# GpSimd's round in the expert loop: landing and index copies first

## The diff under test

In the loop, `land_y(t - 2)` and `copy_idx(t - 1)` move from behind `write_h(t + 1)` to the head of the round. All else keeps its order.

```diff
             with pool.Fori(4, third_last) as t:
+                land_y(t - 2)
+                copy_idx(t - 1)
                 col = rows_col(t + 3)
                 keep_meta(t + 2)
                 fetch_rows(t + 3, col)
                 write_h(t + 1)
-                land_y(t - 2)
-                copy_idx(t - 1)
                 send_y(t - 1)
                 wait_read_h(t + 1)
                 read_h(pool, t + 1, h_in)
```

## What the kernel has to compute

```python
def _moe2_ref(x, w_gate, w1, w2):
    N, D = x.shape                      # 3072, 512
    logits = x @ w_gate                 # 8 experts
    expert_idx = np.argmax(logits, axis=1)
    probs = np.exp(logits - logits.max(-1, keepdims=True))
    probs /= probs.sum(-1, keepdims=True) + 1e-09
    gate_w = probs[np.arange(N), expert_idx]
    out = np.zeros((N, D), dtype=np.float32)
    for e in range(E):
        mask = expert_idx == e
        h = np.maximum(x[mask] @ w1[e], 0.0)      # 1024 wide
        out[mask] = gate_w[mask, None] * (h @ w2[e])
    return out
```

## Where the time went without the edit

| what | us |
|---|---|
| time before, median of 3 | 986.57 (986.27 to 990.11) |
| the profiled execution's own time | 994.53 |
| span of the profile | 992.3 |
| TensorE matmul, busy | 956.9 (96%) |
| VectorE, busy | 654.8 (66%) |
| ScalarE, busy | 584.9 (59%) |
| GpSimd, busy | 521.5 (53%) |

### Its profile

How to read it: one execution, slowest core, us unless ns; L and a number is a source line. 1 busy time by engine, 2 the same in 40 slices (tenths; PEclk the granted TensorE clock), 3 DMA queues, 4 the chain that set the end, 5 groups by cost and what they waited for, 6 DMA issues and landing times.

```text
span 992.3 us, 19325 instructions
## 1 busy us (share of the span) xinstructions
PE 956.9 (96%) x5728; PEld 772.6 (78%) x5729; DVE 654.8 (66%) x1138; ACT 584.9 (59%) x1300; POOL 521.5 (53%) x627
## 2 busy tenths in 40 slices
PE   7999999999999999999999999999997998989998
PEld 4787778888888888888888888887875877777876
DVE  3787788867876877687678778854554534637341
ACT  5998788767766767667767777832333323325221
POOL 2796354544554464446445645724555555556552
PEclk8999999999999999999999999999999999999999
DMA  7999614940891096039101211206777754753342
GB/s 279 364 401 372 240 43 141 359 139 1 268 363 49 17 357 220 0 128 343 38 0 36 84 41 43 75 26 189 229 222 228 230 166 146 224 169 127 127 138 100
DMA packets 69042, 166.74 MB, mean 168 GB/s; under 512 B 8503, under 2 KB 15287, under 8 KB 68992
## 3 DMA queue, kind: packets, MB, share of 16 engines
q1 hardware_dynamic: 52560, 121.16, 35.7%
q0 software_dynamic: 16128, 44.90, 14.4%
q10 hardware_dynamic: 304, 0.04, 0.0%
HBM read 81.43 MB, written 85.43 MB: 168 GB/s over the span
## 4 chain that ended last, share of the span: by engine, by line
PE 64%; issue 14%; DMA 10%; ACT 3%; POOL 3%; POOLq 2%; DVE 2%; SPq 0%; DVEq 0%; ACTq 0%
PE PS L747 25%; PE PS L584 25%; DMA h_by_quadrant<-h_sb 4%; DMA e_raw<-w_exp 3%; PE PS L629 3%; PE PS L619 3%; DMA qk<-qk_all 2%; PE PS L691 2%; PE PS L680 2%; PE PS L663 2%; PE PS L800 1%; POOLq L377 1%; PE PS L657 1%; ACT y_sb L1009 1%; ACT weights L927 1%
## 5 line engine op out<-in xcount | busy, mean ns | idle before, releaser
L584 PE MATMUL PS<-xs,weights 128*128 (+1 forms) x1152 | 280.8, 392 | 0.0
L1672 POOL TENSOR_TENSOR g_lo<-g_sb,g_hi 128x512 fp32r<-128x512 f32 x96 | 124.8, 1300 | 264.0 <-ACT g_hi L1062 264.0
L584 PEld LDWEIGHTS PS<-xs,weights 128*128 128x128 f32 x1152 | 213.7, 188 | 44.0
L747 PE MATMUL PS<-weights,g_hi 128*128 128x512 f32 x768 | 238.0, 391 | 1.5 <-POOL g_lo L1672 0.9
L747 PEld LDWEIGHTS PS<-weights,g_hi 128*128 128x128 f32 x768 | 143.1, 188 | 35.0 <-issue 3.1
L629 PE MATMUL PS<-weights,h_hi 128*128 (+1 forms) x432 | 139.5, 405 | 13.8 <-ACT y_sb L1009 13.6
L747 PE MATMUL PS<-weights,g_lo 128*128 128x512 f32 x384 | 149.5, 389 | 0.0
L1043 ACT ACTIVATE b_ln<-PS,cf 128x512 f32<-128x512 f32 x96 | 66.0, 687 | 131.0 <-PE PS L584 130.7
L619 PE MATMUL PS<-weights,xg_hi 128*128 (+1 forms) x400 | 125.9, 396 | 6.5 <-DVE xg_lo L1270 6.5
L1675 POOL TENSOR_TENSOR den<-den,b_r 128x512 f32<-128x512 f32 x96 | 127.9, 1332 | 3.6 <-ACT b_r L1070 3.3
L1339 DVE SCALAR_TENSOR_TENSOR den<-den,b_r 128x512 f32<-128x512 f32 x96 | 66.0, 688 | 76.6 <-POOL den L1675 76.6
(11 more groups left out here) (240 smaller groups left out, 1508.3 us busy)
## 6 DMA issues: line engine op xcount, KB each, us to landing
rows_by_expert<-pad_rows SPq DMA_DIRECT2D x16, 1799.0 KB, 21.4
e_raw<-w_exp SPq DMA_DIRECT2D x34, 512.0 KB, 4.4
qk<-qk_all SPq DMA_DIRECT2D x32, 420.0 KB, 6.1
rows_by_expert<-pad_rows SPq DMA_DIRECT2D x8, 1542.0 KB, 21.5
vw<-v_all SPq DMA_DIRECT2D x32, 384.0 KB, 6.0
h_by_quadrant<-h_sb POOLq DMA_DIRECT2D x23, 512.0 KB, 3.6
h_t<-h_by_quadrant POOLq DMA_DIRECT2D x92, 128.0 KB, 2.9
rows_by_expert<-pad_rows SPq DMA_DIRECT2D x8, 1285.0 KB, 18.6
```

Of the source, the lines that this page charges most:

```text
L584: last = pe.matmul(PS[:, H_BANK + f % 2, :], w[:, wp], rhs, start=k == 0, stop=k == 3 * KT - 1)
L747: last = pe.matmul(PS[:, ACC_BANK + s, :], gp[:, f % 2, s * P:(s + 1) * P], w[:, wp], start=f == 0 and k == 0, stop=f == FT - 1 and k == 2)
L1672: pool.tensor_tensor(g_lo[:, q], g_sb[:], g_hi[:, q].bitcast(F32), ALU.subtract).then_inc(g_lo_done, 1)
```

## Measured

Change in run time: +0.49%.

The changed kernel takes 991.56 us (median of 22 runs, 985.82 to 998.87), the kernel before 986.94 us (22 runs). The ratio is 1.0049, with a 95% interval of 1.0028 to 1.0071: about 4.8 us slower, by half a per cent, with an interval of 2.8 to 7.0 us.

A forecast was written before the change was run, and what follows sets the result against it. GpSimd's own round was taken to set the expert loop's pace. The terms +4.75 - 0.8 - 1.5 gave about +2.4 us, taken as 1.9 us since overlap may be larger: 988.5 us, range 983 to 993.

The forecast's parts named there:

- the later fetch of x: Rival from the experiments, expert loop: the loss comes from x being fetched 0.33 us later; no chance was given.
- GpSimd's round as what bounds the loop: Expert loop: GpSimd's own round sets the pace over 20 rounds, while TensorE has slack in most.
- The gain hidden a second time behind the landing of h: Between write and reads of h: landing 2.9 plus 0.81 us is 3.71 us, so the 1.64 us drain wait stays hidden.
- The gain of 0.1 us in each of about 8 light rounds: Between write and reads of h: 0.1 us gained per light round, entered in the sum as -0.8 us.
- The copies' cost of 0.25 us a round, 4.75 us in 19 rounds: Ahead of fetch and write: copies took 0.31 us, part may overlap register work, so 0.25 us a round is added.
- The landing of the send should cost nothing: Landing wait moved to the round's head: the send is 5 us old by then, so no cost.
- The 1.5 us gained at the end by an earlier start of TensorE: Once, at the end: TensorE no longer starts behind ScalarE's drain, put at 1.5 us, then runs without a stall.
- a larger overlap: Copies at the head: their overlap may be larger, so 1.9 us was taken instead of about 2.4 us.
- within 0.5%: Whole kernel: time within 0.5% of before, chance 0.68; faster by over 0.5% had 0.12, slower 0.20.
- The rival that the earlier send disturbs the write of h: Rival from the experiments: the send, 1.6 us earlier, disturbs the write of h and weight loads; no chance was given.

## Looking back

### Why the prediction was right

The main cause of the 4.8 us: the two copies and the landing wait ahead of them moved from a place where they ran for nothing, while the written h was landing, to the head of GpSimd's round, where the fetch of x and the write of h have to wait for them. In each of the 20 rounds of the loop the stretch from the reads of h to the next write grew from 7.46 to 7.79 us, by 0.33 us. That work in this place becomes time is shown by a large dose: with twenty further copies there, and no tile moved, the stretch was 9.35 us, 1.89 us over before, and the kernel took 1019.18 us, 33.0 us more, which is 0.7 to 1.0 us for each us added in 20 rounds. At that rate 0.33 us make 4.8 to 6.7 us; 4.8 us were measured, with an interval of 2.8 to 7.0. What stays open is whether it is the later write of h or the later fetch of x that costs, as both stand behind the dose.

- GpSimd's round as what bounds the loop: right in the main, as the twenty copies show. Not in every round: in four of 19 the stretch was already 7.77 to 8.78 us in the kernel before, which hid part of the change.
- The gain hidden a second time behind the landing of h: right, and the step that mattered most. The wait of 1.64 us for ScalarE's drain went away and one of 1.84 us for the landing stood in its place; from write to reads an undisturbed round took 3.71 us before and 3.73 us after. The Trainium skill says of a DMA issued by GpSimd, in "DMA: Bandwidth & Descriptors", section "Anatomy of one DMA", that its time is about 2.0 us and bytes over 436e3 a microsecond; for 512 KB that would be 3.2 us as an estimate. The trace has 2.93 us, and it decides. Either way the landing is longer than the 1.9 us in which write and send are issued.
- The gain of 0.1 us in each of about 8 light rounds: missed, it was 0. Nothing was left of 3.71 us, because landing (2.93) and what follows it (0.80) fill it. The count was low too: 10 of the 20 rounds in the trace of before took 3.7 us from write to reads.
- The copies' cost of 0.25 us a round, 4.75 us in 19 rounds: near for the copies, too low for what was moved. The loop has 20 rounds, and the stretch grew by 0.33 us, 6.6 us in all. With only the landing wait moved to the head it grew by 0.09 us; that leaves 0.24 us for the copies, if the parts add. With the copies in the loop replaced by a bare semaphore increment the stretch was 7.63 us, so such a signal alone costs 0.08 us. Of 19 rounds' 6.3 us the changed kernel's trace holds 3.2 us, because of the four rounds named above, which took 7.77 to 7.80 us in it.
- "The landing of the send should cost nothing": this step failed. Its wait never stalled, but issuing it there lengthened the stretch by 0.09 us, 1.8 us in 20 rounds, a term that the sum put at nothing.
- The 1.5 us gained at the end by an earlier start of TensorE: this step failed. Before, TensorE ran without a gap for the last 43.6 us; after, it waited for reads of h until 17.7 us ahead of the end. From the loop's last write to the end it took 36.3 us after, and 34.4 and 35.7 us in two traces of before, so no gain is to be seen. A loss isn't shown either: 1.6 of the 1.9 us between 34.4 and 36.3 come from TensorE's clock, which fell to the level of 1.2 GHz after an idle time of 2.27 us in the changed kernel and stayed up after 2.35 us in that trace of before; and with landing and copies between the fetch of x and the write the end took 33.9 us. Taking ScalarE's drain from ahead of TensorE's product uncovered the next wait, for h.

The sum was 4.75 - 0.8 - 1.5, 2.45 us, and 1.9 us was taken for a larger overlap, which went the wrong way; measured were 4.8 us. The cost was taken too low, and two gains were counted that were none. The direction, the range and "within 0.5%" as the likeliest case held, the last narrowly, at 1.0049, and with a centre 2.9 us off that owes something to luck.

The rival that the earlier send disturbs the write of h is not borne out: the waits from write to reads, summed over 19 rounds, were 80.0 to 85.1 us in three kernels with an early send and 82.8 to 87.0 us in four traces with a late one. What stays open is the price of small steps. With two fixed copies at the head (+0.13 us a round) the ratio was 1.0037, with the landing wait alone (+0.09 us) 1.0051, with landing and copies just ahead of the write (+0.34 us) 1.0025, each within about 0.003, and the unchanged kernel came out at 1.0021 against itself. Their order is not to be trusted, and what each adds to a round is known from its rounds alone.

The rival that stands is the later fetch of x. With landing and copies behind that fetch and just ahead of the write, the stretch was as long as in the changed kernel, yet the kernel took 987.94 us, 3.6 us less than the changed one and hardly more than before. TensorE waited 5.5 us in all for the split x there, 11.0 us in the changed kernel and 6.5 and 7.8 us in two traces of before. These are ten runs and single traces: a hint that the fetch carries a good part of the 4.8 us, not a proof. Twenty copies between the fetch and the write would tell.

### What to carry to other kernels

A queue's round has stretches in which it waits for a transfer anyway; small work there can be free (ten copies were, in the undisturbed rounds, but not beside VectorE's splitting of weights), and the same work on the other side of that transfer's issue lengthens the round. Before moving an instruction to free a later wait, look which second wait ends at the same moment: here landing plus 0.80 us, 3.73 us, stood right behind the 3.71 us that the first wait made. And an extra wait that never stalls still had a price here, 0.09 us a round, in the queue of the engine that sets the pace. Where one trace is set against another, look at TensorE's granted clock first: one fall of it was worth 1.6 us here, a third of the effect.

### What the runs showed of the hardware

- Where tiles lie counts. A new tile of 40 bytes a partition, placed ahead of the dense layer's tiles, raised the mean of its matmuls from 392 to 397 ns and the layer from 546.5 to 556.0 us; in both kernels that had it, and not in the one with 80 bytes at the end. Which of the moved tiles does it was not tried.
- GpSimd's smallest copies can wait behind VectorE. Ten copies of one column took 1.24 us, and 4.6 to 5.3 us in the six rounds in which VectorE subtracted four 128x1024 tiles meanwhile (4.7 us). The Trainium skill, "GPSIMD Engine Reference", section "Specifications", says that GpSimd's interfaces to SBUF are shared with VectorE, with contention where VectorE's instruction has two SBUF inputs. The subtractions have two (raw weights and their upper part), and the trace agrees; no run varied VectorE's work.
- A longer round can shorten other waits. With 1.89 us more in each stretch, the waits from write to reads fell from 84.3 to 73.1 us over 19 rounds. Why was not tested.
- Two copies at fixed addresses at the head of a round cost 0.13 us, less than their own 0.31 us: the idle time between them and the next copy was 0.54 us, where it was 0.71 us without them.
- Much the same idle time can bring TensorE's clock down or not. After 2.27 us the granted clock fell to 0.50 and 24 matmuls took 7.36 us; after 2.35 us, in another trace, it stayed at 1.00 and they took 5.73 us.
